# A drain of GpSimd at the head of each gather of expert rows

### What is the reference?

```python
def _moe2_ref(x, w_gate, w1, w2) -> np.ndarray:   # N 1536, D 512, E 8, F 1024
    N, D = x.shape
    E = w_gate.shape[1]
    cap = N // E
    logits = x @ w_gate
    flat = logits.flatten()
    order = np.argsort(-flat)
    assigned = -np.ones(N, dtype=np.int64)
    counts = np.zeros(E, dtype=np.int64)
    for idx in order:
        tok, e = (int(idx) // E, int(idx) % E)
        if assigned[tok] >= 0 or counts[e] >= cap:
            continue
        assigned[tok] = e
        counts[e] += 1
        if (assigned >= 0).all():
            break
    out = np.zeros((N, D), dtype=np.float32)
    for e in range(E):
        mask = assigned == e
        h = np.maximum(x[mask] @ w1[e], 0.0)
        out[mask] = h @ w2[e]
    return out.astype(np.float32)

def reference(**kwargs):
    ...
    attn_out = _attn_ref(**attn_kwargs)           # 2 x 8 heads, 768 tokens, width 64
    B, H, S, D = attn_out.shape
    x = np.ascontiguousarray(attn_out.transpose(0, 2, 1, 3)).reshape(B * S, H * D)
    x = _moe_ref(x=x, **moe_kwargs)               # relu(x @ w_in)**2 @ w_out, 512 to 2048 to 512
    return _moe2_ref(x=x, **moe2_kwargs)
```

### What does the change do?

One line is added in the function that issues a gather: GpSimd drains before it waits for the token list. The function is called eight times, once for each expert; from the third expert on, a scatter stands right before it in GpSimd's program.

```diff
         @block.gpsimd
         def _(pool):
             def gather(s, i):
+                pool.drain()
                 pool.wait_ge(list_ready, s + 1)
                 if past(s, 2):
                     pool.wait_ge(xtp, s - 1)
```

### What does the profiler show before the change?

The page is one execution under the profiler, slowest core; times in us unless marked ns, Lnnn a source line. Parts: engine busy times, 40 slices in busy tenths (PEclk is TensorE's granted clock), DMA queues, the critical chain, the costliest instruction groups (busy, mean ns, idle before and its releaser), DMA issues. The chain is left out here.

```text
span 802.5 us, 13779 instructions
## 1 busy us (share of the span) xinstructions
PE 769.9 (96%) x4596; PEld 701.0 (87%) x4597; DVE 369.3 (46%) x866; ACT 378.7 (47%) x664; POOL 399.6 (50%) x326
## 2 busy tenths in 40 slices
PE   7999999999999999999999999996599999999996
PEld 5898889889888888899999989995399999999995
DVE  7576576566654543332242235224654454454000
ACT  3677767777776654645554564541012222122221
POOL 5577777777776886545655575661100120011111
PEclk9999999999999999999999999996589999999998
DMA  6675776674553000100010010001444744564731
GB/s 159 147 176 129 158 172 144 148 173 114 138 117 123 0 1 0 40 2 0 0 39 0 0 40 1 0 1 39 149 160 152 250 145 146 209 208 164 252 125 40
DMA packets 43692, 81.44 MB, mean 101 GB/s; under 512 B 17176, under 2 KB 17176, under 8 KB 43136
## 3 DMA queue, kind: packets, MB, share of 16 engines
q1 hardware_dynamic: 41440, 74.58, 33.3%
q0 software_dynamic: 2048, 6.29, 2.3%
q10 hardware_dynamic: 160, 0.00, 0.0%
HBM read 54.55 MB, written 6.29 MB: 76 GB/s over the span
## 5 line engine op out<-in xcount | busy, mean ns | idle before, releaser
L312 POOL TENSOR_TENSOR pt_lo<-pt,pt_hi 128x768 fp32r<-128x768 f32 x64 | 117.7, 1845 | 51.6 <-ACT pt_hi L445 44.1
L926 PE MATMUL banks<-xt_hi,split_parts 128*128 128x384 f32 (+1 forms) x512 | 141.3, 337 | 0.5 <-POOL split_parts L950 0.5
L950 POOL TENSOR_TENSOR split_parts<-w_in_sb,split_parts 128x512 fp32r<-128x512 f32 x64 | 84.9, 1326 | 85.6 <-ACT split_parts L943 84.2
L1123 DVE TENSOR_TENSOR h<-relu 128x384 f32<-128x384 f32 x64 | 42.9, 670 | 177.3 <-ACT relu L932 177.2
L1207 PE MATMUL banks<-split_parts,h_hi 128*128 128x512 f32 x384 | 120.6, 395 | 0.2
L438 ACT ACTIVATE pt<-banks 128x768 f32<-128x768 f32 x96 | 78.1, 813 | 65.5 <-PE banks L701 55.8
L559 DVE TENSOR_REDUCE mx<-banks 128x1 f32<-128x768 f32 x96 | 90.4, 956 | 23.6 <-PE banks L728 19.6
L926 PEld LDWEIGHTS banks<-xt_hi,split_parts 128*128 128x128 f32 x512 | 93.5, 188 | 3.5 <-issue 0.9
L1727 PE MATMUL banks<-x_cols,w_in_sb 128*128 128x192 f32 x512 | 94.8, 338 | 0.0
L1741 PE MATMUL banks<-expert_hidden,w_out_sb 128*128 128x192 f32 x512 | 92.2, 332 | 0.0
L954 POOL TENSOR_TENSOR split_parts<-w_out_sb,split_parts 128x512 fp32r<-128x512 f32 x64 | 84.4, 1318 | 13.7 <-ACT split_parts L946 13.7
(11 more groups left out here) (225 smaller groups left out, 1321.9 us busy)
## 6 DMA issues: line engine op xcount, KB each, us to landing
w_in_sb<-in_moe_w SPq DMA_DIRECT2D x8, 2048.0 KB, 9.5
w_out_sb<-in_moe_w SPq DMA_DIRECT2D x8, 2048.0 KB, 8.4
w_in_sb<-in_moe_w_in SPq DMA_DIRECT2D x8, 512.0 KB, 7.1
w_out_sb<-in_moe_w_out SPq DMA_DIRECT2D x8, 512.0 KB, 5.7
w_out_sb<-in_k SPq DMA_DIRECT2D x16, 192.0 KB, 3.9
w_out_sb<-in_q SPq DMA_DIRECT2D x16, 192.0 KB, 4.0
v_raw<-in_v SPq DMA_DIRECT2D x16, 192.0 KB, 3.5
ka<-split_parts SPq DMA_DIRECT2D x16, 192.0 KB, 3.0
```

Source lines behind the costliest of these rows:

```text
L312: pool.tensor_tensor(pt_lo[x % 2][:], pt[j % 2][:], pt_hi[x % 2][:].bitcast(fp32), ALU.subtract).then_inc(los, 1)
L926: last = pe.matmul(PB[i][:, 0:HALF], w_[:, k, :], x_[:, xs], start=n == 0, stop=n == 3 * DT - 1)
L950: pool.tensor_tensor(wil[i], in_view(f), wih[i].bitcast(fp32), ALU.subtract).then_inc(wils, 1)
L1123: dve.tensor_tensor(h32[i][:], r32[i][:], r32[i][:], ALU.mult)
```

### How long did it take before?

| what | value |
|---|---|
| median of three runs | 804.52 us |
| time of the profiled execution | 804.21 us |
| its span, first to last instruction | 802.5 us |
| mean granted TensorE clock | 0.974 |
| PE busy | 769.9 us (96%) |
| DVE busy | 369.3 us (46%) |
| ACT busy | 378.7 us (47%) |
| POOL busy | 399.6 us (50%) |
| PE busy, 602 to 770 us | 167.85 of 168.00 us |
| POOL busy, 602 to 770 us | 24.03 of 168.00 us |

### What was expected?

The prediction took TensorE to bound the kernel where the change acts; drains hide in GpSimd's idle time and any delay of the last gather in slack, so the sum was 0 us: 804.6 us, between 803.7 and 805.9.

### Did it help?

New time over old: 1.0118, so slower.

The kernel with the drains took 813.28 us (median of four runs, 812.38 to 817.47), the kernel before 804.6 us (four runs, 804.21 to 805.75). The ratio is 1.0118 with a 95% interval of 1.0081 to 1.0156, about 9 us slower. The record holds 31 runs of the kernel with the drains in all, 809.1 to 821.12 us with a median of 814.1. The profiled execution took 816.96 us, its span is 815.2 us, against 804.21 and 802.5 before: it is one of the slower ones.

The account below looks back on a forecast made before the run.

Parts of the forecast that it names:

- the other side: Drain at the gather's head: it waits until the scatter's data have landed, not only for GpSimd's own work; chance one in twenty.
- The strongest way to slower: Steady gathers: drain waits for the scatter's landing, gathers come 3 to 4 us later, 816 us in all; one in twenty.
- The slack: Time between gathered rows landing and the transposes that need them: 1.4 us at a steady gather, 2.7 us at the last.
- the dear reading: Drain holds each gather until the scatter's data land, 7.6 us after issue: 816 us in all, chance one in twenty.

### Why was the prediction wrong?

The prediction said 804.6 us (803.7 to 805.9); the measured time is 813.28 us.

**The main cause.** A drain of GpSimd holds it until the indirect transfers that it issued before have landed. The drain was put between the scatter of one expert's rows and the gather of the next but one's. It ended about 0.2 us after the scatter's data were down (7.4 to 7.7 us after issue in the steady experts), so the last steady gather began 5.75 us after the start of its token list's row instead of 1.06 us (5.4 to 6.2 us at the other four), and TensorE waited for the gathered rows at five of eight experts, 8.8 us in all in the profiled execution. Three comparisons show that this is the cause. With the drain taken away and a plain wait for the scatter's landing in its place the kernel took 813.01 us. With the same eight drains ahead of the scatter it took 803.7 us. With the drain left in place but the scatter's landing cut to 3.3 us, by a load of 0.5 MB in place of 2 MB beside it, it took 803.76 us, and 804.67 us with that load and without the drain. That the waits sum to about the difference of the medians is chance: the profiled execution is 12.75 us slower than the one before, and the rest is told below under the clock.

**The step that failed.** "If the drain only waits for what GpSimd itself has in hand, it finds nothing open after the scatter's second issue has ended, and costs its own dispatch, which I estimate at 0.1 us or so." Behind the five steady scatters it took 8.6 to 9.3 us, and 3.8 us behind the last; even the first drain of the kernel, with no transfer ahead of it, took 0.5 us. The row of an indirect transfer on GpSimd, 0.94 us, was read as the whole of what GpSimd has in hand. The Trainium skill, page "Perfetto Trace Analysis", section "DMA Instruction — SWDGE (GPSIMD)", says that the end which the profiler shows is that of writing the descriptors, and not of moving the data. This case's trace agrees: 0.94 us for the row, 7.6 us to landing. What a drain waits for, the runs here show.

**The argument for that step** was that nothing shows GpSimd busy between issue and landing. That was no evidence: a drain is an instruction of the sequencer and appears in no busy row, and neither does what it waits for. And the trace of the kernel before could have answered the question. At the very end of the program GpSimd drains behind its last scatter (L1302 is the line of the block's end). The second half's row, its landing in the stretch from 795 to 803 us, and that drain, all of the kernel before:

```profile
798.16 0.92 POOL L1406 DMA_INDIRECT out<-expert_out,rows_of_out  x1 [0.30 <-issue]
...
out<-expert_out,rows_of_out POOLq DMA_INDIRECT x2, 2.7
...
L1302 POOLq DRAIN  x1: 5052/5052/5052, 797.2 to 797.2; - x1
```

The drain ran from 797.2 to 802.3, past the row's end at 799.1 and past the landing near 800.9. A drain that found nothing open once the issue had ended would have been over by 799.2, with the 0.1 us of the prediction. So a chance of one in twenty for the other side was too sure.

**What was right.** The strongest way to slower was named with its mechanism and priced at 816 us from the landing of 7.6 us; the measured median is 813.28, and the 31 runs took 809.1 to 821.12. Its parts were off in both directions, so that the sum came near is in part luck. It counted about 2 us for each of six experts; measured were 1.19, 1.25, 1.26, 2.45 and 2.67 us for five. It had a gather come 3 to 4 us later; it came 4.7 us later, since 1.1 to 1.2 us pass between the landing and the gather's row, and the price left them out. The slack was sized well where it was read: at the last steady expert the gather came 4.69 us later after its list, it landed 0.6 us sooner after issue (3.1 in place of 3.7 us), and 1.4 us were slack, which leaves 2.7 us against a measured wait of 2.67 us. In the four experts before it the slack, reckoned the same way, was 2.6 to 3.3 us, and the waits are smaller. The last gather was delayed too (idle for 2.92 us in place of 1.07, where a few tenths were foreseen), and TensorE did not wait: no load of a first weight runs beside that scatter, which lands in 2.8 us, and the 2.7 us of slack hold the delay.

**What was not priced: the clock.** In the profiled execution TensorE's transposes for the last two gathers came 13.7 and 13.8 us later than before (760.14 against 746.40, 783.49 against 769.67), but the waits are only 8.8 us. About 1 us of the rest was there by 602 us (the second gather's first row at 602.39 against 601.35), where the drains have no wait to show for it; that is as large as the spread of the kernel before. Some 3 us lie in the one expert after the wait of 2.45 us: between its transposes and the next 31.94 us passed (728.20 to 760.14), against 26.02 us before (720.38 to 746.40), of which the next wait explains 2.67; in each of the other experts 0.1 to 0.2 us are left. In that expert the granted clock fell to 0.50 for some 6.8 us, and the time lost is about half of that. In the trace with the plain wait in place of the drain, 7.8 us longer than before, the waits are only 4.3 us, and the two longer ones, of 1.66 and 1.97 us, were each followed by 3.4 us at 0.50; the two experts behind them lose 3.6 us beyond their waits. The waits themselves are in both traces of slow kernels, but the clock falls after some of them only, which fits the wider spread: 809.1 to 821.12 us over 31 runs with the drain, 812.0 to 822.99 over four with the plain wait, where the kernel before stays within 4.2 us over 25 runs. How the 9 us between the medians divide into waits and clock no trace shows.

**What was not priced: the end.** The last transposes came 13.8 us later, but the span is only 12.7 us longer. From the start of the last issue of a scatter to the end of the span it is 4.3 us in the three traces without the added drains (798.16 to 802.5 in the kernel before), and 3.2 us in the three with them (811.98 to 815.2 here). The last scatter's landing is the same, 2.7 us; what differs is the drain at the block's end, 5.05 us in the kernel before and this here:

```profile
L1302 POOLq DRAIN  x1: 3977/3977/3977, 811.0 to 811.0; - x1
```

It ended 1.4 us after the landing before, and 0.1 to 0.3 us after it in the kernels that had drained earlier. So the added drains give back 1.1 us at the end. That can account for most of why the two kernels with harmless drains came out about 0.2% (1.6 us) below the kernel before, the one with the drains ahead of the scatter and the one with the smaller load (ratios 0.998 and 0.9979, both intervals just below 1). With the smaller load the kernel with drains is 0.9 us faster than the one without. Why an earlier drain shortens the last one stays open.

**Why the landing took 7.6 us.** The load of 2 MB, the next expert's first weight, is issued 0.7 us ahead of the scatter and takes 9.5 us. The Trainium skill, page "DMA: Bandwidth & Descriptors", section "Queues, rings and completion order", says that a DMA engine takes its queues in turn, packet by packet. The runs agree so far as they go: 7.6 us beside a load of 2 MB, 3.3 us beside one of 0.5 MB, 2.8 us beside none; how the packets took their turns no run shows. So the drain tied the gather, which had been nearly free of that load (3.5 to 4.2 us to landing beside it, 3.1 us alone), to its traffic.

### What carries over to other kernels?

Before a drain or any fence is called free, ask what was issued ahead of it on that engine, and take the time to landing, not the row of the issue: behind an asynchronous transfer the fence costs the landing. The place decides; the same eight drains cost 9 us on the one side of the scatter and nothing on the other, where a wait of 16 to 20 us covers them. Before an instruction is priced by argument, look for the same one elsewhere in the trace, in the sequencer's rows too, which the timeline leaves out: here a drain behind a scatter stood at the program's end and took 5.05 us. Where no row shows what an instruction waits for, the chance of the dear reading should be large, and its price (here 816 us) belongs in the range.

### What did the runs show of the hardware that was not expected?

A drain of GpSimd waits for the data of its indirect transfers, and in both directions: for a scatter to device memory (8.6 to 9.3 us beside a 2 MB load, 3.8 us without it) and for a gather into on-chip memory (4.58 us, ending when the rows landed). It ends 0.1 to 0.3 us after the landing. Only where no drain had come since the first gather did it end 1.4 us after, at the end of the three kernels without the added drains. Against a plain wait for the same landing it adds about 0.2 us.

A wait of 2.45 us on TensorE, after more than 100 us at full clock, was followed by some 6.8 us at half clock in the profiled execution; waits of 1.19 to 1.26 us were not, and neither was one of 2.67 us. With the plain wait in place of the drain, waits of 1.66 and 1.97 us were each followed by 3.4 us at half clock, and waits of 0.30 and 0.35 us were not.
